# The last batch's fold moved behind the first transform, and its copies to one queue

**Profiler page.** How to read it: one execution, slowest core, us unless ns; L and a number is a source line. 1 busy time by engine, 2 the same in 40 slices (tenths; PEclk the granted TensorE clock), 3 DMA queues, 4 the chain that set the end, 5 groups by cost and what they waited for, 6 DMA issues and landing times.

```text
span 1108.0 us, 17569 instructions
## 1 busy us (share of the span) xinstructions
PE 1086.6 (98%) x6028; PEld 946.2 (85%) x6028; DVE 404.5 (37%) x803; ACT 490.8 (44%) x1086; POOL 665.3 (60%) x591
## 2 busy tenths in 40 slices
PE   5999999999999999999999999999999999999998
PEld 5888787668989999899999995989989899899897
DVE  5899887646323223232232114332112121121211
ACT  5777776123434343344334433443434434444432
POOL 6577796335656666566665661565655665566564
PEclk9999999879999999999999999999999999999999
DMA  7666765541000000000000441000000000000000
GB/s 237 178 181 187 218 193 140 178 155 48 1 1 1 1 1 1 1 0 0 0 0 2 135 131 38 1 1 29 1 1 29 1 28 0 0 28 0 29 1 29
DMA packets 24076, 61.06 MB, mean 55 GB/s; under 512 B 2962, under 2 KB 2964, under 8 KB 23496
## 3 DMA queue, kind: packets, MB, share of 16 engines
q1 hardware_dynamic: 23824, 59.68, 17.6%
q10 hardware_dynamic: 184, 0.49, 0.2%
HBM read 43.65 MB, written 4.72 MB: 44 GB/s over the span
## 4 chain that ended last, share of the span: by engine, by line
PE 88%; POOL 5%; DMA 3%; issue 1%; SPq 1%; DVE 0%; ACT 0%; POOLq 0%; DVEq 0%; ACTq 0%
PE banks_ps L579 36%; PE banks_ps L593 36%; PE banks_ps L1265 3%; PE banks_ps L1284 2%; PE banks_ps L286 2%; PE banks_ps L417 2%; POOL q_pair L890 2%; PE banks_ps L717 2%; PE banks_ps L608 1%; PE banks_ps L366 1%; DMA fold_rev<-fold_mid 1%; DMA sin_seq<-seq_tab 1%; POOL q_pair L885 1%; DMA raw<-kq 1%; PE banks_ps L1287 1%
## 5 line engine op out<-in xcount | busy, mean ns | idle before, releaser
L633 POOL TENSOR_TENSOR w_lo<-w_raw,w_hi 128x512 fp32r<-128x512 f32 x192 | 248.8, 1296 | 266.4 <-ACT w_hi L629 266.4
L664 DVE SCALAR_TENSOR_TENSOR h_lo<-banks_ps,h_hi 128x384 fp32r<-128x384 f32 x192 | 107.1, 558 | 545.3 <-ACT h_hi L660 545.3
L642 POOL TENSOR_TENSOR w_lo<-w_raw,w_hi 128x512 fp32r<-128x512 f32 x192 | 247.5, 1289 | 42.3 <-ACT w_hi L638 41.2
L579 PE MATMUL banks_ps<-inT_hi,w_hi 128*128 128x384 f32 x768 | 260.6, 339 | 0.0
L579 PE MATMUL banks_ps<-inT_hi,w_lo 128*128 128x384 f32 x768 | 258.7, 337 | 0.0
L579 PE MATMUL banks_ps<-inT_lo,w_hi 128*128 128x384 f32 x768 | 257.8, 336 | 0.0
L593 PE MATMUL banks_ps<-w_hi,h_lo 128*128 128x512 f32 x576 | 227.8, 396 | 0.0
L593 PE MATMUL banks_ps<-w_lo,h_hi 128*128 128x512 f32 x576 | 227.4, 395 | 0.0
L593 PE MATMUL banks_ps<-w_hi,h_hi 128*128 128x512 f32 x576 | 224.9, 390 | 0.0
L660 ACT ACTIVATE h_hi<-banks_ps 128x384 fp32r<-128x384 f32 x192 | 94.5, 492 | 265.2 <-PE banks_ps L579 265.2
L638 ACT ACTIVATE w_hi<-w_raw 128x512 fp32r<-128x512 f32 x192 | 121.0, 630 | 155.4 <-PE banks_ps L593 155.4
(11 more groups left out here) (118 smaller groups left out, 1094.5 us busy)
## 6 DMA issues: line engine op xcount, KB each, us to landing
raw<-kq SPq DMA_DIRECT2D x32, 576.0 KB, 4.7
v_sb<-v_tiles SPq DMA_DIRECT2D x16, 320.0 KB, 4.6
q_mask<-q_pair SPq DMA_DIRECT2D x32, 144.0 KB, 2.7
w_raw<-w1a SPq DMA_DIRECT2D x16, 256.0 KB, 5.3
w_raw<-w2a SPq DMA_DIRECT2D x16, 256.0 KB, 6.3
w_raw<-w1b SPq DMA_DIRECT2D x16, 256.0 KB, 2.7
w_raw<-w2b SPq DMA_DIRECT2D x16, 256.0 KB, 3.0
out<-x_flat SPq DMA_DIRECT2D x5, 768.0 KB, 3.6
```

The costliest lines, as they stand in the source:

```text
L579: m = nc.tensor.matmul(hid_ps[r][:, 0:CN], a[:, r, kd, :], b[:, parity, kd, :], start=kd == 0 and b is inT_hi and a is w1_hi, stop=kd == K ...
L633: nc.gpsimd.tensor_tensor(w1_lo[:, slab % 2, :, :], w1_raw[:, slab, :, :], w1_hi[:, slab % 2, :, :].bitcast(F32), ALU.subtract).then_inc(w ...
L642: nc.gpsimd.tensor_tensor(w2_lo[:, slab % 2, :], w2_raw[:, slab, :], w2_hi[:, slab % 2, :].bitcast(F32), ALU.subtract).then_inc(w2_lo_done, 1)
L664: nc.vector.scalar_tensor_tensor(h_lo[:, slab % 2, :], hid_ps[slab % 2][:, 0:CN], 0.0, h_hi[:, slab % 2, :].bitcast(F32), ALU.max, ALU.sub ...
```

**Starting point.**

- measured, median of 3: 1109.91 us (1099.29 to 1110.18)
- the profiled execution's own time, and its span: 1109.77 us, 1108.0 us
- TensorE busy: 1086.6 us, 98% of the span
- share of the chain of waits: TensorE 88%, GpSimd 5%, DMA 3%
- transforms of g = 0, of g = 1: 192.15 to 232.5 us, 232.5 to 265.2 us
- last fold, VectorE's half: 208.28 to 211.98 us
- last fold, GpSimd's half: 208.39 to 213.77 us
- TensorE's idle time before L417, for `v_sb`: 0.56 us

**Reference program.**

```python
mask = (pos[:, None] // 64) >= (pos[None, :] // 64)
attn = softmax(where(mask, q @ k.T / 8, -1e9));  x = concat_heads(attn @ v)     # (4, 576, 512)

X = np.fft.fft(np.fft.fft(x, axis=1), axis=2)          # layer 1
u = x + np.real(X)
un = (u - mean(u)) / sqrt(var(u) + 1e-6)
x = u + relu(un @ moe_w_ch1) @ moe_w_ch2               # 512 -> 2048 -> 512

u = x + (x.transpose(0, 2, 1) @ U @ V).transpose(0, 2, 1)   # layer 2, rank 32
out = u + relu(u @ moe2_w_ch1) @ moe2_w_ch2
```

**Change tried.** Both fold halves move to the start of g = 1. All five copies of the last batch go from the loads' queue. The tables and the last values are issued within the loop over the units. The copies into `x_flat` (`flatten`) are issued in two parts each. On TensorE the Nyquist row comes after the first batch of its pair instead of ahead of it, the last pair's output rows after the first two transforms, and the cosine banks swap places. The waits' counts follow.

```diff
-                    if b < B - 1:
-                        reverse_rest(sp)
+                    reverse_rest(sp)
 ...
+                    if u == UNITS - 2:
+                        sp.wait_ge(low_queries, u)
+                        for h in range(2):
+                            after(sp, low_keys[h], PAIRS - 2)
+                        sp.dma_start(cos_seq[:, :, :], seq_tab[0]).then_inc(tables_in, 16)
+                        sp.dma_start(sin_seq[:, :, :], seq_tab[1]).then_inc(tables_in, 16)
+                    if u == UNITS - 1:
+                        for half in range(2):
+                            after(sp, pv_done[half], PAIRS - 3)
+                        load_values(PAIRS - 1)
 ...
-                    if b > 0 and n == 2:
-                        flatten(b - 1)
+                    if b > 0 and n in (1, 3):
+                        flatten(b - 1, n // 2)
 ...
-                sp.wait_ge(low_queries, UNITS)
-                for h in range(2):
-                    after(sp, low_keys[h], PAIRS - 1)
-                for half in range(2):
-                    after(sp, pv_done[half], PAIRS - 3)
-                load_values(PAIRS - 1)
-                sp.dma_start(cos_seq[:, :, :], seq_tab[0]).then_inc(tables_in, 16)
-                sp.dma_start(sin_seq[:, :, :], seq_tab[1]).then_inc(tables_in, 16)
-                flatten(B - 2)
+                for part in range(2):
+                    flatten(B - 2, part)
 ...
-                fold_half(nc.gpsimd, pool, folded, 1)
                 pool.wait_ge(norm_done, PAIRS)
 ...
                 for g in range(B // 2):
                     if g:
+                        fold_half(nc.gpsimd, pool, folded, 1)
                         for i in range(CT):
                             pool_rstd(pool, i, i)
 ...
-                act.wait_ge(folded_last, FOLD_LEVEL)
-                reverse_rest(act)
 ...
                     if g:
+                        fold_half(nc.vector, dve, folded_last, 0)
                         dve.wait_ge(u_low_done, CT)
 ...
-                            if (g, b, m) == (0, 1, 0):
-                                fold_half(nc.vector, dve, folded_last, 0)
 ...
-                    pe.wait_ge(folded, fold_end(2 * g + 1))
-                    if 2 * g + 1 == B - 1:
-                        pe.wait_ge(folded_last, FOLD_LEVEL + 4)
-                    (Nyquist matmuls, then the last pair's output rows if g == 0)
                     for b in range(2):
                         pe.wait_ge(folded, fold_end(2 * g + b))
                         if 2 * g + b == B - 1:
                             pe.wait_ge(folded_last, FOLD_LEVEL + 4)
+                        if b:
+                            (the same Nyquist matmuls)
                         for m in range(2):
-                            for table, pair, bank, free in ((cos_seq, q + m, m, ev_even),
+                            for table, pair, bank, free in ((cos_seq, q + m, 1 - m, ev_even),
                                                             (sin_seq, q + 2 + m, 2 + m, ev_odd)):
 ...
+                            if (g, b, m) == (0, 0, 0):
+                                pe_out_rows(pe, PAIRS - 1, free=())
```

More of the change, by code:

```diff
@@ L506, in fold_columns @@
             engine.tensor_tensor(mid[:, 0:2, tiles, 1:P], low, high, ALU.add).then_inc(semaphore, 1)
-        XF_DMAS = [16 * n for n in (3, 5, 8, 10)]
+        XF_DMAS = [16 * 3 * (b + 1) for b in range(B)]
         UPPER = HD * 5
@@ L765, in copy_high, with flatten @@
                                  ).then_inc(high_copied[o], 16)
-                def flatten(b):
+                def flatten(b, part):
                     sp.wait_ge(norm_done, PPB * (b + 1))
@@ L775, in move_rows @@
                                      ).then_inc(xf_in, 16)
-                    if b % 2 == 0:
+                    if b % 2 == 0 and part == 0:
                         move_rows(slice(0, 64), slice(0, 1), slice(0, 64), slice(0, 1))
                         move_rows(slice(0, 64), slice(1, 5), slice(64, 128), slice(1, 5))
+                    elif b % 2 == 0:
                         move_rows(slice(64, 128), slice(0, 4), slice(0, 64), slice(1, 5))
-                    else:
-                        move_rows(slice(64, 128), slice(4, 5), slice(0, 64), slice(0, 1))
-                        move_rows(slice(0, 128), slice(5, 9), slice(0, 128), slice(1, 5))
+                    elif part == 0:
+                        move_rows(slice(64, 128), slice(4, 5), slice(0, 64), slice(0, 1))
+                        move_rows(slice(0, 128), slice(5, 7), slice(0, 128), slice(1, 3))
+                    else:
+                        move_rows(slice(0, 128), slice(7, 9), slice(0, 128), slice(3, 5))
                 def reverse(b):
@@ L837, in _ @@
                 reverse(B - 1)
-                flatten(B - 1)
+                for part in range(2):
+                    flatten(B - 1, part)
                 for j in range(4):
@@ L1001, in _ @@
                         for m in range(2):
-                            act.wait_ge(y_done, 9 * g + 4 * b + 2 * m + 2 + FREE1)
-                            src = psum[m]
+                            act.wait_ge(y_done, 9 * g + 5 * b + 2 * m + 1 + FREE1)
+                            src = psum[1 - m]
                             nc.scalar.activation(y_even[:, m, S * b:S * b + HALF], src[:, 0:HALF], ACT.Copy)
@@ L1106, in _ @@
                         for m in range(2):
-                            dve.wait_ge(y_done, 9 * g + 4 * b + 2 * m + 3 + FREE1)
+                            dve.wait_ge(y_done, 9 * g + 5 * b + 2 * m + 2 + FREE1)
                             src = psum[2 + m]
@@ L1119, in _ @@
                                 dve.wait_ge(small_tables, 48)
-                            dve.wait_ge(y_done, 9 * g + 1 + FREE1)
+                            dve.wait_ge(y_done, 9 * g + 5 + FREE1)
                             for c in range(2):
@@ L1257, in _ @@
                             pe.wait_ge(folded_last, FOLD_LEVEL + 4)
+                        if b:
+                            if g:
+                                pe.wait_ge(u_low_done, FPG - 1)
+                                pe.wait_ge(odd_copied, FPG - 1)
+                            for t in range(FT):
+                                rows = fold_rows(t)
+                                mm = nc.tensor.matmul(psum[6 + g][0:2, 0:HALF], mid[0:rows, 2 * g:2 * g + 2, 3, t, 0],
+                                                      cos_seq[0:rows, t, :], start=t == 0, stop=t == FT - 1)
+                            mm.then_inc(y_done, 1)
                         q = PPB * (2 * g + b)
                         for m in range(2):
-                            for table, pair, bank, free in ((cos_seq, q + m, m, ev_even),
+                            for table, pair, bank, free in ((cos_seq, q + m, 1 - m, ev_even),
                                                             (sin_seq, q + 2 + m, 2 + m, ev_odd)):
```

**Outcome.** New time over old: 0.9949, so faster.

| | before | changed |
|---|---|---|
| measured beside each other, median of 20 | 1107.92 us | 1097.87 us |
| lowest to highest | 1098.59 to 1137.23 | 1094.86 to 1100.39 |
| the profiled execution, its span | 1109.77, 1108.0 us | 1095.52, 1093.7 us |

At the medians the changed kernel is 10.05 us faster, 0.9%. The ratio on record, 0.9949 with a 95% interval of 0.993 to 0.9969, leaves out executions more than 1.5% above the quickest of their kernel, so that the executions of the kernel before near 1136 us are not in it.

A forecast was written before the change was run, and what follows sets the result against it. TensorE, busy for 98% of the span, was taken to bound the kernel, so only its idle time and slow stretches could be won: 1.2 + 0.5 + 1.4 + 8.2 + 1.3 = 12.6 us, giving 1097.0 us, range 1094 to 1103.

The forecast's parts named there:

- That the wait brings the fall: Model transform, after TensorE's 1.43 us wait at tile 2: the granted clock's fall supposed, with an "if", to follow from the wait.
- The wait itself: TensorE's wait at tile 2 of the model transform, for VectorE's part of the last batch's fold: 1.4 us saved.
- The tables: TensorE's wait for the sine table before the transforms: gone with tables issued a head sooner, 1.2 us saved.
- The last values: TensorE's 0.56 us wait for the last values, whose load moves ahead: probably gone too, 0.5 us saved.
- The fall: Lower granted clock, 0.50 through 220 to 226 us: without it 8.2 us saved on tiles 2 to 8, 1.3 on Nyquist.
- the sum: All savings added: 1.2 + 0.5 + 1.4 + 8.2 + 1.3 = 12.6 us, so 1097.
- faster by over 1%: Outcome given chance 0.64, beside 0.31 for within 1% and 0.05 for slower by over 1%.
- The prediction's worst case: Fold halves outlast their cover, TensorE waits, clock falls over the second transform, at some 20 us: about 1117 us.
- The moved work is hidden: GpSimd's fold half, 5.4 us, starting about 1.4 us after TensorE's last tile, fits under 7.4 us of third-batch transforms.

**Why the prediction was right.**

The forecast was 1097.0 us, and the changed kernel took 1097.87 us. **The main cause is that TensorE no longer waits for VectorE at the third tile of the model transform.** In the kernel before, VectorE did its half of the last batch's fold amid the evictions (the steps that take TensorE's results out of its banks), and TensorE stood still for 1.43 us. In the profiled execution its granted clock fell to the lower level about 1 us later, and by their mean clock 22 of 34 executions had a fall. The fall cost far more than the wait, 7.7 us or 34.9 us at the medians. In the changed kernel no such wait is left, and 20 of 20 executions kept a mean clock of 0.997 or more.

- **That the wait brings the fall** the prediction only supposed ("if no wait brings the fall on"). For this place in the kernel it is shown now. With nothing but a wait of 1.37 us put into the changed kernel, by two idle reductions on VectorE, 7 of 12 executions fell; in the traced one the clock fell 22 us before the weight loads that in the kernel before started about when it fell. With as many reductions spread so that TensorE did not wait for them, 10 of 10 did not fall, on a chip where 9 of 14 executions of the kernel before did. With the fold halves alone put back the wait was 3.1 us, and 4 of 4 fell. The Trainium skill, page "TensorE: Matmul & The Clock Gate", section "A second HAM failure mode: psum-queue depth-cycling", tells of another kernel, in bf16, where frequent short idle times between groups of matmuls make the clock go back and forth between its levels. The trace here agrees with it in part: a single idle time of 1.43 us stands ahead of the fall, and the clock then stays down for 20 us instead of swinging.
- **Not every wait brings one.** With the tables and the last values late again, TensorE waited 2.2 and 1.1 us just ahead of the transforms, and 9 of 10 executions did not fall; in the traced one the granted clock was 1.00 behind both waits.
- **The wait itself**, put at 1.4 us: with the wait put back and no fall behind it the kernel took 1099.26 us, 1.4 more than the changed one.
- **The tables**, put at 1.2 us: with the tables and the last values late again it took 1099.12 us without a fall, 1.3 more. No run puts the tables alone back. This difference and the one above are between medians of 5 to 20 executions that range over 3 to 6 us, so they are rough.
- **The last values**, put at 0.5 us, brought nothing against the kernel before. TensorE still waits 0.6 us at that place, now for ScalarE, and so it does with the early loads put into the kernel before alone. A wait that a load ends last had another one close behind it.
- **The fall**, put at 9.5 us from the one profile (8.2 in the tiles, 1.3 in the Nyquist row): the executions of before that fell for about 20 us by their mean clock have a median of 1108.46 us, those that did not 1100.76, so it cost 7.7 us at the medians. This term was read from one execution, of 1109.77 us, at the upper end of those, and taken for every one. The time of the changed kernel came out all the same, because the start of the sum, 1109.91 us, the middle one of three executions, was of that kind too: less 9.5 it is 1100.4, close to the clean 1100.76.
- **What the sum missed** is that the kernel before has three kinds of execution. Of 34, 12 did not fall, 7 fell for about 20 us, and 15 fell for much longer, at a median of 1135.63 us, 34.9 us above the clean ones. The forecast 12.6 us is the gain against one kind. Against the clean executions the gain is 2.9 us (1100.76 to 1097.87), about the sum of the two waits measured one by one, 1.4 + 1.3; against the long falls it is 38. The size of the measured gain is therefore partly luck. Of the 20 executions beside the changed kernel, 8 took up to 1103.7 us, 7 took 1107.74 to 1110.18 and 5 took 1135.72 or more, so their median, 1107.92, is the time of a short fall; in two later sets it was 1109.04 and 1120.37. At the medians the gain was 0.9%, just short of the "faster by over 1%" that the prediction gave a chance of 0.64. The prediction's worst case priced a moved fall at 20 us; a fall that lasts to the end of the transforms costs more.
- **The moved work is hidden**, as counted: GpSimd's half took 5.40 us and ended 0.70 us before TensorE needed it. The weight loads that now start 12 us later delayed nothing; TensorE waits for none of them up to 280 us.

What decides, after the same wait, whether the clock falls, and whether for 20 us or for 78, stays open: executions of one kernel, on one chip, show all three. That the executions without a fall waited too is inferred from their times, since none with this wait was traced without a fall. One of ten executions with late tables took 1151.29 us without a trace; its waits ahead of the transforms may be the cause, but that was not shown. No run took back by itself what else changed: the five copies on one queue, the copies into `x_flat` in two parts, and TensorE's new order. They do not keep the clock up by themselves, since it fell with the fold halves alone put back.

**What to carry to other kernels.**

Where TensorE's work comes in short tiles whose results others evict, price a wait of TensorE not by its length but by the clock behind it: look at the granted clock for some tens of us after every wait, and compare several executions before taking one for typical. The length of a wait does not tell: here 1.4 us in the model transform brought a fall in more than half of the executions, and 2.2 us ahead of the transforms (traced once) went with none in nine of ten. Move work that others can do at any time out of the evictions that TensorE waits for, to where TensorE has a block of matmuls that need none of them, and check that it ends before the block does. A wait that one load ends is worth only the distance to the next thing that ends late.

**What the hardware showed that I had not expected.**

A busy TensorE did not get its clock back by itself for tens of us. In the traced execution of the changed kernel with only a wait of 1.37 us put back, the rows below (start and end; length; busy us of TensorE, its weight loads, VectorE, ScalarE, GpSimd; granted clock; DMA share; GB/s) show TensorE busy for all of 70 us at 0.50, through the last tiles of the first model transform, the second sequence transform and nearly all of the second model transform; the clock rose only within 291 to 292 us, 5 us into the large matmuls of L579.

```profile
215.00:230.00 15.00, 15.00 (x53) 11.76 (x53) 6.78 (x17) 3.25 (x9) 4.43 (x7) 0.50 0.00 0
230.00:285.00 55.00, 55.00 (x148) 35.06 (x148) 24.26 (x58) 8.53 (x25) 16.71 (x22) 0.50 0.33 115
```

In the profiled execution of the kernel before it rose near 235 us, 2.7 us into the second sequence transform, which starts at 232.53:

```profile
234.00:235.00 1.00, 1.00 (x4) 0.26 (x2) 0.86 (x3) 0.58 (x2) 0.25 (x2) 0.50 0.03 8
235.00:236.00 1.00, 1.00 (x4) 0.29 (x2) 0.81 (x3) 0.00 (x0) 0.83 (x3) 0.87 0.00 0
```

So 1.4 us of waiting could cost about 35 us in all. Within one execution the length of the fall differed by place: in the traced execution of the kernel before with only the tables and the last values loaded early, it also fell twice during attention, behind waits of 3.10 and 2.56 us, and was back after about 3 us each time, while behind the wait in the model transform it stayed down for about 78 us. In the changed kernel with these loads late again, a wait of 3.06 us at the first of these two places brought no fall. That the clock is down is seen only in the granted clock and in the durations of the matmuls: by its busy share, TensorE looked full.
